# Unit 0's second GEMM in full float32 on the raw weight and the unrounded hswish

**Trace summary.** How to read it: one execution, slowest core, us unless ns; L and a number is a source line. 1 busy time by engine, 2 the same in 40 slices (tenths; PEclk the granted TensorE clock), 3 DMA queues, 4 the chain that set the end, 5 groups by cost and what they waited for, 6 DMA issues and landing times.

```text
span 930.5 us, 14826 instructions
## 1 busy us (share of the span) xinstructions
PE 880.1 (95%) x5721; PEld 809.7 (87%) x5721; DVE 496.5 (53%) x797; ACT 431.7 (46%) x653; POOL 71.6 (8%) x64
## 2 busy tenths in 40 slices
PE   6976988899999999999999999999999999999996
PEld 3656988899998989998989999998888888888886
DVE  5787797597687687786786443732121211111111
ACT  6756755746755755755664333732121222222211
POOL 1000000000000000000000000002122121312221
PEclk9997999999999999999999999999999999999998
DMA  9678334343344343343332316110020202010001
GB/s 349 196 216 291 62 105 119 86 110 112 88 112 119 91 115 114 84 121 111 88 112 67 89 43 236 45 50 11 1 68 1 68 1 69 1 49 19 7 28 36
DMA packets 65754, 85.86 MB, mean 92 GB/s; under 512 B 8209, under 2 KB 51857, under 8 KB 65681
## 3 DMA queue, kind: packets, MB, share of 16 engines
q1 hardware_dynamic: 65680, 84.87, 30.4%
HBM read 45.22 MB, written 11.01 MB: 60 GB/s over the span
## 4 chain that ended last, share of the span: by engine, by line
PE 58%; DVE 13%; ACT 12%; issue 9%; SPq 6%; DMA 2%; DVEq 0%; ACTq 0%
PE hb L954 11%; PE hb L813 9%; PE acc L833 9%; PE acc L976 8%; PE bQ L954 5%; PE bR L954 5%; PE acc L907 3%; DVE g_sb L1269 3%; SPq L348 3%; PE bP L976 3%; ACT t_sb L1058 2%; DVE x_sb L1159 2%; DVE gL L1222 2%; PE hb L907 1%; PE bR L863 1%
## 5 line engine op out<-in xcount | busy, mean ns | idle before, releaser
L813 PE MATMUL hb<-xHL,winH 128*128 128x384 f32 x768 | 163.3, 348 | 9.1 <-DMA xHL<-yHL 8.8
L813 PEld LDWEIGHTS hb<-xHL,winH 128*128 128x128 f32 x768 | 134.4, 192 | 11.8 <-DMA xHL<-yHL 9.6
L1048 ACT CAST gH<-g_sb 128x384 fp32r<-128x384 f32 x128 | 65.8, 514 | 157.2 <-DVE g_sb L1269 157.2
L833 PE MATMUL acc<-gH,woutH 128*128 128x384 f32 x384 | 129.7, 338 | 8.8 <-DVE gL L1222 3.9
L1360 POOL TENSOR_TENSOR pL<-p_sb,pH 128x512 fp32r<-128x512 f32 x48 | 67.0, 1395 | 847.4 <-ACT pH L1109 847.4
L833 PE MATMUL acc<-gH,woutL 128*128 128x384 f32 x384 | 129.1, 336 | 0.0
L833 PE MATMUL acc<-gL,woutH 128*128 128x384 f32 x384 | 128.9, 336 | 0.0
L1269 DVE SCALAR_TENSOR_TENSOR g_sb<-t_sb,hb 128x384 f32<-128x384 f32 x128 | 71.0, 554 | 97.8 <-ACT t_sb L1058 92.1
L1058 ACT ACTIVATE t_sb<-hb,cst 128x384 f32<-128x384 f32 x128 | 74.1, 579 | 63.6 <-PE hb L813 63.3
L813 PE MATMUL hb<-xHL,winL 128*128 128x384 f32 x384 | 88.4, 338 | 0.0
L833 PEld LDWEIGHTS acc<-gH,woutH 128*128 128x128 f32 x384 | 72.3, 188 | 11.3 <-issue 8.1
(11 more groups left out here) (152 smaller groups left out, 1593.0 us busy)
## 6 DMA issues: line engine op xcount, KB each, us to landing
F<-QKc SPq DMA_DIRECT2D x48, 146.2 KB, 3.1
F<-QKs SPq DMA_DIRECT2D x48, 146.2 KB, 3.1
xHL<-yHL SPq DMA_DIRECT2D x48, 144.0 KB, 2.7
QKs<-in_qk_x_dram SPq DMA_DIRECT2D x8, 768.0 KB, 5.7
AR<-in_a_re_x_dram SPq DMA_DIRECT2D x8, 576.0 KB, 3.9
AI<-in_a_im_x_dram SPq DMA_DIRECT2D x8, 576.0 KB, 5.2
v_sb<-in_v_dram SPq DMA_DIRECT2D x24, 192.0 KB, 2.6
x_dram<-x_sb SPq DMA_DIRECT2D x24, 192.0 KB, 2.1
```

Source lines behind the costliest of these rows:

```text
L813: mm = pe.matmul(o, w[:, kk * DF1 + ft * P:kk * DF1 + (ft + 1) * P], xv(u)[:, 2 * kk + part, :], start=(i == 0), stop=(i == 8))
L833: mm = pe.matmul(acc[m][:, 0:UNIT], w[:, ft * DM + m * P:ft * DM + (m + 1) * P], gg[:, (n % 3) * UNIT:(n % 3 + 1) * UNIT], start=(ft == 0 ...
L1048: act.copy(gH[:, (n % 3) * UNIT:(n % 3 + 1) * UNIT], g_sb[:, :]).then_inc(s["hswish_high"], 1)
```

**Timings so far.**

| | before |
|---|---|
| median of 3 runs | 930.41 us |
| the profiled execution | 932.32 us |
| its span | 930.5 us |
| mean granted TensorE clock | 0.984 |
| TensorE (PE) busy | 880.1 us, 95% |
| VectorE (DVE) busy | 496.5 us, 53% |
| ScalarE (ACT) busy | 431.7 us, 46% |

**Computes.**

```python
def _moe_ref(x, w_in, w_out):            # x 3072x384, w_in 384x2048, w_out 2048x384
    h = x @ w_in
    relu6 = np.clip(h + 3.0, 0.0, 6.0)
    g = h * relu6 / 6.0                  # hswish
    return (g @ w_out).astype(np.float32)

def _moe2_ref(x, w1, w2, w3, w_out):
    a = x @ w1
    b = x @ w2
    h = a * b @ w3
    return (h @ w_out).astype(np.float32)
```

**Change tried.** In unit 0 the second GEMM takes one float32 product in place of three float32r ones: the raw weight, which lies in the place of woutL until the split overwrites it, against g unrounded, kept in three buffers in the place of gH. Unit 0 has no gH and gL. The splits of pieces 2 to 7 are put at later slots, in the order 0 to 7; those of the second weight wait until unit 0's GEMM has used the raw piece, and the last two fall into unit 1.

```diff
+        g0_at = where[0]
         gH = at("gH", 3 * UNIT, F32R)
+        g0_sb = at("g0_sb", 3 * UNIT, F32, g0_at)
...
-        ORDER_W = (0, 1, 4, 2, 5, 6, 3, 7)
-        HIGH_W = dict(zip(((-1, 7), (-1, 8), (-1, 9), (0, 0), (0, 1), (0, 2), (0, 4), (0, 8)), ORDER_W))
-        LOW_W = dict(zip(((-1, 7), (-1, 8), (-1, 9), (0, 2), (0, 3), (0, 4), (0, 5), (0, 9)), ORDER_W))
+        ORDER_W = (0, 1, 2, 3, 4, 5, 6, 7)
+        HIGH_W = dict(zip(((-1, 7), (-1, 8), (0, 1), (0, 4), (0, 6), (0, 10), (0, 14), (1, 2)), ORDER_W))
+        LOW_W = dict(zip(((-1, 7), (-1, 8), (0, 2), (0, 5), (0, 9), (0, 13), (1, 2), (1, 6)), ORDER_W))
...
         def split_L(eng, i):
             eng.wait_ge(s["w_high"], w_ready(i))
+            if i >= PIECES // 2:
+                eng.wait_ge(s["mlp1_step"], 4 * (i - 3))
...
             def gemm2(n):
 
                 ft, u = n % FT1, n // FT1
-                pe.wait_ge(s["hswish_high"], n + 1)
-                pe.wait_ge(s["hswish_low"], n + 1)
-                if n == 0:
-                    pe.wait_ge(s["w3_row_copied"], FT2)
-                if u == 0 and ft % 4 == 0:
+                if u == 0:
+                    if n == 0:
+                        pe.wait_ge(s["w3_row_copied"], FT2)
+                    if ft % 4 == 0:
+                        pe.wait_ge(s[f"w_dma{PIECES // 2 + ft // 4}"], 16)
+                    pe.wait_ge(s["hswish"], n + 1)
+                    for m in range(KT):
+                        mm = pe.matmul(acc[m][:, 0:UNIT], woutL_raw[:, ft * DM + m * P:ft * DM + (m + 1) * P],
+                                       g0_sb[:, (n % 3) * UNIT:(n % 3 + 1) * UNIT],
+                                       start=(ft == 0), stop=(ft == FT1 - 1))
+                    mm.then_inc(s["mlp1_step"], 1)
+                    return
+                pe.wait_ge(s["hswish_high"], n + 1 - FT1)
+                pe.wait_ge(s["hswish_low"], n + 1 - FT1)
+                if u == 1 and ft % 4 == 0:
                     pe.wait_ge(s["w_high"], w_ready(PIECES // 2 + ft // 4))
                     pe.wait_ge(s["w_low"], w_ready(PIECES // 2 + ft // 4))
...
             def high_g(n):
 
+                if n < FT1:
+                    return
...
             def low_g(n):
 
-                dve.wait_ge(s["hswish_high"], n + 1)
+                if n < FT1:
+                    return
+                dve.wait_ge(s["hswish_high"], n + 1 - FT1)
...
-                        if n >= 1:
-                            dve.wait_ge(s["hswish_low"], n)
-                        dve.scalar_tensor_tensor(out=g_sb[:, :], in0=t_sb[:, :], scalar=6.0,
+                        if n > FT1:
+                            dve.wait_ge(s["hswish_low"], n - FT1)
+                        if 3 <= n < FT1:
+                            dve.wait_ge(s["mlp1_step"], n - 2)
+                        g_out = g0_sb[:, (n % 3) * UNIT:(n % 3 + 1) * UNIT] if u == 0 else g_sb[:, :]
+                        dve.scalar_tensor_tensor(out=g_out, in0=t_sb[:, :], scalar=6.0,
```

**Outcome.** The edit hardly moved the run time (-0.41%).

| | before | after |
|---|---|---|
| median of 15 runs each | 930.35 us | 926.37 us |
| ratio after/before, 95% interval | | 0.9959 [0.9947, 0.9972] |
| the profiled execution, its span | 932.32 us, 930.5 us | 925.94 us, 924.2 us |

So the change is worth 0.41%, about 3.8 us, where 7.9 were forecast. The two profiled executions lie 6.3 us apart in span. Runs of one kernel scatter over some 5 us (928.22 to 933.67 before, 924.39 to 929.71 after), so the ratio and not this pair says how much was won; the pair says where.

What follows compares the result with a forecast made beforehand. The prediction took unit 0 as close to bound by TensorE (62.5 of 70.9 us busy). 9.3 saved, less 1 for the x wait and 1 for splits, plus a bit for the start, gave 7.9: 930.4 to 922.5 us, range 918 to 927.

Steps and rivals of the forecast that it cites:

- unit 0 can shrink since the other engines lose work too: Unit 0: ScalarE loses 8.2 us of roundings, VectorE 8.8 of subtractions, so unit 0 can shrink by about 9 us.
- the loop to the second GEMM gets two hops (rounding, subtraction) shorter: Unit 0: the loop hidden, relu, hswish that feeds TensorE is shortened by two hops; no separate size given.
- a float32 product is cheaper than three float32r ones: Unit 0's second GEMM: about 0.33 us against 0.52 a group, 0.19 less, 48 times, 9.3 us saved.
- The second weight's splits: Unit 1: two splits of the second weight now fall there, on a busy VectorE, and cost 1 us.
- an earlier start: Unit 0: first split no longer ahead of the first second GEMM; a bit more gain, from 7.3 to 7.9 us.
- The longer wait for unit 1's first x: Turn to unit 1: the last chunk's x still needs its steps, so TensorE's 2.74 us wait grows by about 1 us.
- The way to the other side: ScalarE and VectorE's chain sets unit 0's length, clock falls oftener, unit 1's splits cost some 5 us: 935 us; slower 0.05.

**Why the prediction was right in its direction and too high in its size.**

The main cause of the measured gain is that unit 0 no longer rounds g on ScalarE and no longer subtracts on VectorE. The kernel before with these two left out (the product with the low part of g takes the high part), and nothing moved or made dearer, took 923.38 us: 6.7 us less than before by its ratio, 0.9928 [0.9914, 0.9942]. Each kernel was timed beside the kernel before, and the differences here go by these ratios, so they can be some 1 us off the difference of two medians. The changed kernel gives back 2.9 us of that, and comes out 3.8 us faster (0.9959 [0.9947, 0.9972]).

- **That unit 0 can shrink since the other engines lose work too: right, and more than a condition.** I put this work (8.2 us on ScalarE and 8.8 on VectorE) beside TensorE's as what lets TensorE's saving show. It is the whole saving. Put back alone into the changed kernel, it cost 7.2 us (932.71 us, against 926.37); taken away alone from the kernel before, it gave 6.7; taken away with the splits already moved, it gave 6.8 (from 932.20 to 924.92 us). The traces show how: before, the chain of waits through unit 0 ran over ScalarE and VectorE (the hswish had 9.0% of it, and no group of TensorE was listed), and TensorE was idle for 8.66 of 75.34 us. ScalarE stood 22.1 us of it, in 15 waits, for VectorE's hswish, since the rounding came next in its order and the preparation of a later unit's attention stood behind it; VectorE was busy 62.73 us. After, one wait of 0.5 us for the hswish is left, TensorE is busy 69.76 of 69.86 us, and its two GEMMs lead the chain with 25.1 and 21.8%. No run leaves out only the rounding or only the subtraction, so how much came from ScalarE's waits and how much from the work on either engine stays open.
- **That the loop to the second GEMM gets two hops (rounding, subtraction) shorter: there, but it's worth nothing by itself.** In the changed kernel with the rounding and the subtraction put back and TensorE not waiting for them, the time was 933.85 us, no less than with the wait (932.71 us).
- **That a float32 product is cheaper than three float32r ones, 9.3 us in all: this step failed, in its sign.** The kernel before has 64 float32 products of the same shape in the folding of w3 and w_out2, and I took 14 matmul records of them in 4.68 us for 14 products. A float32 product leaves two records, so they were 7: the product costs 0.646 us, not 0.33, and the three float32r ones 0.520. The change adds 48 times 0.126, 6.0 us, of TensorE work. (Even with 0.33 us, 48 times 0.19 is 9.1 and not 9.3.) The Trainium skill, "FP8 and Floating Point Precision", section "TensorE Precision Notes", says that true FP32 takes 4 passes through the array. The trace agrees roughly, 0.646 us being 3.7 times the 0.173 us of a float32r product. The misreading could have been found before: the trace has 128 records for the 64 products in the code.
- **The price of that: small, since there was idle time for it to fill.** With three float32r products in place of the float32 one, and all else as in the changed kernel, the time was 924.92 us, 1.0 us less by the ratios (their intervals overlap; with the rounding and subtraction kept, the same swap showed 1.4, or 0.5 by the medians, and again the intervals overlap). In unit 0 and 1 together the changed kernel's TensorE was busy 3.74 us more and idle 3.26 us less. Of the 6.0 us some 2.3 did not show as busy time, and the clock agrees: length times (1 - granted clock) is 67.70 x 0.03 + 76.80 x 0.04 = 5.1 us with the three products, and 69.86 x 0.04 = 2.8 us in the changed kernel, whose unit 1 shows 1.00. That is one profile of each, and a clock with two decimals leaves up to 0.7 us open in each; that the clock is held up by the denser TensorE was not tried by itself.
- **The second weight's splits: 1 us forecast, about 2 measured.** Moved alone, they made the kernel 2.0 us slower (932.20 us, 1.0021 [1.0010, 1.0032]); with the rounding and the subtraction gone it is 1.9 us by the ratios (923.38 against 924.92 us), with intervals that just overlap. In the kernel with the splits moved alone, two of them, 1.75 us on VectorE and 1.48 us on ScalarE, fell at the turn of unit 0 to unit 1, and there VectorE's lead over the kernel before went from 3.3 to 0.2 us. Two more, 3.5 us together, fell on VectorE in unit 1. The 0.6 us that I added for an earlier start had no row behind it, and no run shows it by itself; it did not make up for this.
- **The longer wait for unit 1's first x: did not come.** Before, TensorE waited 2.74 us for it; in the changed kernel no such wait is listed. The last chunk's x was ready 6.4 us earlier (VectorE's subtraction for it began at 145.44 us and not at 151.80), because ScalarE and VectorE had caught up. I had let TensorE get ahead and the others stay.
- **The way to the other side, 935 us: did not come, but its premise was right.** ScalarE and VectorE did set the length of unit 0. I drew from it that unit 0 would stay as it was; the change takes work off just these two, and unit 0 came out 5.48 us shorter in the profiles.

Taken one after the other, the steps are -6.7 (rounding and subtraction) + 1.9 (splits) + 1.0 (dearer products) = -3.8 us. That they add up proves nothing, since each is the difference of two neighbouring kernels. What supports them is that each came out much the same in another kernel: 6.7, 6.8 and 7.2 for the first, 2.0 and 1.9 for the second, 1.0 and 1.4 for the third, which is not clear of noise in either place. My sum was -9.3 + 1 + 1 with a bit for the start, -7.9: the largest term had the wrong cause and the wrong sign, and what I had as its permission was the gain. That the time lay inside the range of 918 to 927 us was luck: a gain of 9.3 us that was not there was in large part made up by one of 6.7 us that I had not counted.

**What to carry to other kernels.**

Count the records of an instruction against the code before taking a price from their number. The engine that is busy most (TensorE, 88% of unit 0) need not be the one that sets the time: two engines that hand a value to and fro, each in its own fixed order, did so here. Taking 8.2 and 8.8 us of work off these two was worth 6.7 us, 6.0 us more work on TensorE cost about 1, and letting TensorE go ahead without waiting for that work gave nothing. And take a change apart: its best part alone was worth almost twice the whole. It can't be had as it stands, since the cheaper three products need the rounded g and its low part, but it says where to look.

**What the runs showed of the hardware.**

- A float32 product of 128x128 with 384 columns takes 0.646 us back to back (changed kernel, 92.37 to 94.31 us, granted clock 1.00) and leaves two MATMUL records, on average 0.323 us apart; a float32r one takes 0.173 us (before, 100.18 to 101.74 us, granted clock 1.00) and leaves one.
- Writing g straight as float32r costs VectorE nothing: with three float32r products in the changed kernel's unit 0, the hswish with a float32r output took 553 ns (median of 16), with a float32 output 554 (median of 112).
- In unit 1 of the kernel before TensorE stood 2.68 us for ScalarE's emptying of the sums. Its next products came 0.17 to 0.25 us apart at first, and then 0.32 us: from 171.52 to 174.00 us the granted clock was 0.50, the lower of the two levels (1.2 GHz). In the changed kernel TensorE stood 3.10 us at the same place, after a unit 0 with 0.1 us of idle, and its products came 0.17 to 0.25 us apart and went on at 0.17, at a granted clock of 1.00 from 164.06 to 170.00 us. So the length of the wait doesn't decide it alone. TensorE's timeline in the kernel before:

```profile
170.63 0.41 PE L833 MATMUL acc<-gH,woutH 128*128 128x384 f32 x1 [2.68 <-ACT x_sb L413]
...
171.05 0.35 PE L833 MATMUL acc<-gH,woutL 128*128 128x384 f32 x1
171.22 0.50 PE L833 MATMUL acc<-gH,woutH 128*128 128x384 f32 x1
171.52 0.52 PE L833 MATMUL acc<-gL,woutH 128*128 128x384 f32 x1
171.84 0.52 PE L833 MATMUL acc<-gH,woutL 128*128 128x384 f32 x1
```
